# Slot records in two reads, a DRAIN per slot, and a rearranged start in an attention and mixture-of-experts kernel

## The diff under test

The records of slots 4 to 9 are read as one group with a semaphore of their own, those of slots 10 to 27 as a second group behind the loads of the second expert's last four pieces; VectorE's loop is cut at slot 8 so that each part waits for its own group. GpSimd executes a DRAIN at the end of each slot. The expert vectors are loaded later, and VectorE and GpSimd prepare them in attention pairs 14 and 15. The first k is loaded and its high part made by ScalarE, q and k of the second pair are loaded ahead of the values, and TensorE does 20 transposes of the identity before the first scores.

```diff
-AHEAD, LEAST = 2, 3
+AHEAD, LEAST, NEAR = 2, 3, 10
@@ over_slots
-            with eng.Fori(AHEAD, TILES) as s:
+            if near_slot:
+                with eng.Fori(AHEAD, NEAR - 2) as s:
+                    near_slot(s)
+            with eng.Fori(NEAR - 2 if near_slot else AHEAD, TILES) as s:
                 slot(s)
@@ sync
-            load_qk(0, 0)
-            sp.dma_start(gcol[:, 2 * KD:WCH], g_d).then_inc(s_g, 16)
-            sp.dma_start(emb[:], emb_d).then_inc(s_emb, 16)
-            sp.dma_start(tau[:], tau_d.to_broadcast([P, 1])).then_inc(s_tau, 16)
+            load_q(0, 0)
+            load_qk(1, 1)
             for n in range(2):
-                if n > 0:
-                    load_qk(n, n)
                 load_values(n, n)
+                if n == 0:
+                    sp.dma_start(gcol[:, 2 * KD:WCH], g_d).then_inc(s_g, 16)
                 load_chunk(n, n)
             sp.wait_ge(qk_lo, 2)
             load_qk(2, 0)
+            sp.dma_start(emb[:], emb_d).then_inc(s_emb, 16)
+            sp.dma_start(tau[:], tau_d.to_broadcast([P, 1])).then_inc(s_tau, 16)
@@ sync, behind the tables
-            for s in range(4, SCOLS):
+            for s in range(4, NEAR):
                 load_records(s, entry(sp, "row0", s, 0, RECORDS - P), ld_rec[4])
             with sp.If(orders > 1):
                 load_pairs(expert, 2, range(4, SPLITS))
+            for s in range(NEAR, SCOLS):
+                load_records(s, entry(sp, "row0", s, 0, RECORDS - P), ld_rec[5])
@@ gpsimd
-            pool.wait_ge(s_ev, 1)
-            nc.gpsimd.tensor_tensor(emb_s[:, 1:2], emb_s[:, 0:1], pw[0:E, 1:2], ALU.pow).then_inc(s_epow, 1)
-            split_hi(0, 0, 1)
+            pool.wait_ge(ld_qk[0], 48)
+            split_q(0, 0)
+            pool.wait_ge(k0_hi, 1)
+            pool.wait_ge(qk_hi, 1)
+            pool.sem_inc(qk_hi, 1)
             split_hi(1, 1, 1)
@@ gpsimd, pair 14
+                if type(b) is int and c == CH - 2:
+                    pool.wait_ge(s_ev, 1)
+                    nc.gpsimd.tensor_tensor(emb_s[:, 1:2], emb_s[:, 0:1], pw[0:E, 1:2], ALU.pow).then_inc(s_epow, 1)
@@ gpsimd, slots
             def one_slot(s):
                 gather(s + 2)
                 rows_out(s, idx[:, 1:2])
+                pool.drain()
@@ scalar
+            act.dma_start(k_raw[:, 0, :], kT_d[0:1].rearrange("o p s -> p (o s)")).then_inc(s_k0, 16)
             act.wait_ge(s_id, 3)
             nc.scalar.activation(nmax[:, 0:1], ident[:, 0:1], ACT.Exp).then_inc(s_warm, 1)
+            act.wait_ge(s_k0, 16)
+            nc.scalar.activation(k_hi[:, 0, :], k_raw[:, 0, :], ACT.Copy).then_inc(k0_hi, 1)
+            exps(0, [name for name, _, _ in REGIONS])
             act.wait_ge(s_gc, 1)
-            exps(0, [name for name, _, _ in REGIONS])
@@ vector
-            (the four operations on emb at the start; now emb_squares and emb_unit)
+            dve.wait_ge(k0_hi, 1)
+            nc.vector.tensor_tensor(k_lo[:, 0, :], k_raw[:, 0, :], k_hi[:, 0, :].bitcast(F32), ALU.subtract).then_inc(qk_lo, 1)
             q_rest(0, 0)
-            k_rest(0, 0)
@@ vector, dve_body
                 if ahead:
                     q_rest(i + 2, c % 2)
+                elif not last:
+                    emb_squares()
+                else:
+                    emb_unit()
@@ vector, slots
-            def index(s):
+            def index(s, near=True):
                 if type(s) is int:
                     dve.wait_ge(ld_rec[s], 16)
+                elif near:
+                    dve.wait_ge(ld_rec[4], 16 * (NEAR - 4))
                 else:
-                    dve.wait_ge(ld_rec[4], 16 * (SCOLS - 4))
+                    dve.wait_ge(ld_rec[5], 16 * (SCOLS - NEAR))
@@ tensor
+            for n in range(20):
+                T.transpose(ring[:, 0, P * (n % 4):P * (n % 4) + P], ident[:], ident[:])
             pe.wait_ge(qk_lo, 2)
             scores(0, 0, (3, 2, 0))
```

More of the change, by code:

```diff
@@ L205, in build @@
         s_rec = [sem(f"records_scattered{n}") for n in range(len(BATCHES))]
-        ld_rec = [sem(f"slot_records_loaded{n}") for n in range(5)]
+        ld_rec = [sem(f"slot_records_loaded{n}") for n in range(6)]
         x2t_ready = sem("x2_transposed")
@@ L212, in build @@
         s_emb = sem("emb_loaded")
+        s_k0 = sem("first_k_loaded")
+        k0_hi = sem("first_k_hi")
         s_ev = sem("emb_steps")
@@ L325, in wait_reg, with over_slots @@
             eng.sem_inc(passed[eng.engine], 1)
-        def over_slots(eng, used, slot):
-            with eng.Fori(AHEAD, TILES) as s:
+        def over_slots(eng, used, slot, near_slot=None):
+            if near_slot:
+                with eng.Fori(AHEAD, NEAR - 2) as s:
+                    near_slot(s)
+            with eng.Fori(NEAR - 2 if near_slot else AHEAD, TILES) as s:
                 slot(s)
@@ L347, in _, with load_q @@
                 sp.sem_inc(st_ahead[u], 16)
-            def load_qk(n, u):
-                q_of, k_of = (source[bass.ds(n, 1)].rearrange("o p s -> p (o s)") for source in (qT_d, kT_d))
+            def load_q(n, u):
+                q_of = qT_d[bass.ds(n, 1)].rearrange("o p s -> p (o s)")
                 sp.dma_start(q_raw[0:HD, u, 0:SEQ], q_of[0:HD, :]).then_inc(ld_qk[u], 16)
@@ L354, in load_qk @@
                 sp.dma_start(q_raw[HD:P, u, SEQ:QW], q_of[HD:P, 0:BLOCK]).then_inc(ld_qk[u], 16)
-                sp.dma_start(k_raw[:, u, :], k_of).then_inc(ld_qk[u], 16)
+            def load_qk(n, u):
+                load_q(n, u)
+                sp.dma_start(k_raw[:, u, :], kT_d[bass.ds(n, 1)].rearrange("o p s -> p (o s)")).then_inc(ld_qk[u], 16)
             def load_values(n, u):
@@ L485, in _, with split_q @@
             pool.wait_ge(s_const, 2)
-            pool.wait_ge(s_ev, 1)
-            nc.gpsimd.tensor_tensor(emb_s[:, 1:2], emb_s[:, 0:1], pw[0:E, 1:2], ALU.pow).then_inc(s_epow, 1)
+            def split_q(n, u):
+                nc.gpsimd.tensor_scalar(q_hi[:, u, :], q_raw[:, u, :], float(HD) ** -0.5, 1.0, ALU.mult, ALU.mult
+                                        ).then_inc(qk_hi, 1)
             def split_hi(n, u, loads):
-                wait_reg(pool, ld_qk[u], loads * 64)
+                wait_reg(pool, ld_qk[u], loads * 64 - 16 * (1 - u))
                 if not (type(n) is int and n < 2):
                     wait_reg(pool, s_ready, n * NR - NR)
-                for to, raw_tile, scale in ((q_hi, q_raw, float(HD) ** -0.5), (k_hi, k_raw, 1.0)):
-                    nc.gpsimd.tensor_scalar(to[:, u, :], raw_tile[:, u, :], scale, 1.0, ALU.mult, ALU.mult).then_inc(qk_hi, 1)
+                split_q(n, u)
+                nc.gpsimd.tensor_scalar(k_hi[:, u, :], k_raw[:, u, :], 1.0, 1.0, ALU.mult, ALU.mult).then_inc(qk_hi, 1)
             def normalise(n, lo, hi):
@@ L828, in _ @@
             nc.vector.tensor_copy(rec[:, :, 0].bitcast(I32), token[:]).then_inc(s_gm, 1)
-            dve.wait_ge(s_g, 16)
             dve.wait_ge(s_gm, 2)
[L831 to L843, removed]
             def maxes(n, names):
@@ L891, in _, with emb_squares, emb_unit @@
             k_rest(1, 1)
+            dve.wait_ge(s_g, 16)
+            dve.sem_inc(s_gc, 1)
             inverses(0, 1)
             maxes(0, second_group)
+            def emb_squares():
+                dve.wait_ge(s_emb, 16)
+                nc.vector.scalar_tensor_tensor(emb_sq[:], emb[:], 1.0, emb[:], ALU.mult, ALU.mult,
+                                               accum_out=emb_s[:, 0:1]).then_inc(s_ev, 1)
+            def emb_unit():
+                dve.wait_ge(s_epow, 1)
+                dve.wait_ge(s_tau, 16)
+                nc.vector.tensor_scalar(emb_s[:, 2:3], emb_s[:, 1:2], 1e-6, tau[0:E, 0:1], ALU.add, ALU.mult).then_inc(s_ev, 1)
+                dve.wait_ge(s_ev, 2)
+                nc.vector.reciprocal(emb_s[:, 3:4], emb_s[:, 2:3]).then_inc(s_ev, 1)
+                dve.wait_ge(s_ev, 3)
+                nc.vector.tensor_scalar(emb[:], emb[:], emb_s[:, 3:4], None, ALU.mult).then_inc(s_ev, 1)
             def dve_body(b, c, last):
@@ L1233, in y_out, with dve_slot @@
                 nc.vector.tensor_scalar(yrow, OE[:], perm[:, bass.ds(s, 1), 1], None, ALU.mult).then_inc(y_done, 1)
-            def dve_slot(s, order=None, into=None):
+            def dve_slot(s, order=None, into=None, near=False):
                 if order is not None:
@@ L1240, in dve_slot @@
                     split_lo(order, into, (2,))
-                index(s + 2)
+                index(s + 2, near)
                 xt_lo_out(s + 1)
@@ L1312, in _, with one_slot @@
             used = entry(dve, "used", 0, 1, SLOTS)
-            def one_slot(s):
+            def one_slot(s, near=False):
                 split = entry(dve, "split", s, 0, 1)
@@ L1317, in one_slot @@
                     other = entry(dve, "spar", s, 0, 1)
-                    dve_slot(s, order, bass.ds(1 - other, 1))
+                    dve_slot(s, order, bass.ds(1 - other, 1), near)
                 with dve.If(split < 1):
-                    dve_slot(s)
```

(3 more changed lines are left out.)

## What the kernel has to compute

```python
# 1. attention: q, k, v (4, 8, 576, 64), block-causal in blocks of 64
scores = where(block_i >= block_j, q @ k.T / sqrt(64), -1e9)
attn = softmax(scores) @ v                      # -> x (2304, 512)
# 2. dense: w_in (512, 1024), w_out (1024, 512)
h = x @ w_in
solu = h * softmax(h)
x = (layer_norm(solu) * g_ln) @ w_out
# 3. experts: expert_emb (8, 512), w1 (8, 512, 1024), w2 (8, 1024, 512)
logits = unit(x) @ unit(expert_emb).T / tau
expert_idx = argmax(logits); gate = softmax(logits)[expert_idx]
out[mask_e] = gate * (relu(x[mask_e] @ w1[e]) @ w2[e])
```

## The kernel as it stood

| | |
|---|---|
| profiled execution | 709.21 us, span 707.5 us, mean granted TensorE clock 0.973 |
| busy | TensorE 654.7 us (93%), VectorE 450.5, ScalarE 325.5, GpSimd 218.8 |
| chain of waits | TensorE 82%, VectorE 5%, the sync queue 4%, issue 4% |
| 456.00 to 469.10 us | TensorE busy 0.00 us, granted clock 0.59 |
| 469.10 to 481.00 us | TensorE busy 11.81 us, granted clock 0.88 |
| 481.00 to 494.00 us | TensorE busy 13.00 us, granted clock 1.00 |
| first q pieces | issued at 1.05, 1.70, 2.32 us; first k at 2.96 us |
| first splits | q_hi 7.83 us (0.72 long), k_hi 8.53 (0.66), q_lo 9.39 (0.80), k_lo 10.12 (0.74) |
| load of q, k, a pair of expert weight chunks | 2.7 to 3.0, 3.1 and 4.8 us from issue to landing |

### One profiled run, no edit

How to read it: one execution, slowest core, us unless ns; L and a number is a source line. 1 busy time by engine, 2 the same in 40 slices (tenths; PEclk the granted TensorE clock), 3 DMA queues, 4 the chain that set the end, 5 groups by cost and what they waited for, 6 DMA issues and landing times.

```text
span 707.5 us, 14790 instructions
## 1 busy us (share of the span) xinstructions
PE 654.7 (93%) x4245; PEld 531.6 (75%) x4246; DVE 450.5 (64%) x1057; ACT 325.5 (46%) x699; POOL 218.8 (31%) x306
## 2 busy tenths in 40 slices
PE   2999999999899999999999898649999979999993
PEld 2888888888688888878888676538788767778782
DVE  5898989887338989899999855343222277273221
ACT  2777777777244444444444641422122265162120
POOL 3766576665011312221153433111111111111111
PEclk9999999999999999999999999969999998999998
DMA  6233433431300101010132232253111177140110
GB/s 164 83 100 116 129 104 94 127 99 44 120 30 31 60 30 59 30 60 31 46 91 102 82 99 100 82 197 101 44 44 44 44 259 248 64 149 30 44 45 24
DMA packets 33575, 61.01 MB, mean 86 GB/s; under 512 B 9713, under 2 KB 10865, under 8 KB 33410
## 3 DMA queue, kind: packets, MB, share of 16 engines
q1 hardware_dynamic: 29602, 50.06, 22.3%
q0 software_dynamic: 3936, 10.51, 4.6%
HBM read 47.24 MB, written 13.84 MB: 86 GB/s over the span
## 4 chain that ended last, share of the span: by engine, by line
PE 82%; DVE 5%; SPq 4%; issue 4%; ACT 2%; DMA 1%; POOL 0%; DVEq 0%; ACTq 0%; POOLq 0%
PE OE L1558 14%; PE H L1444 14%; PE HE L1558 13%; PE OUT L1454 12%; PE ring L1358 7%; PE O L1373 7%; PE S L1347 6%; PE HTP L1552 2%; PE TR L1474 2%; PE S L1340 2%; SPq L317 2%; SPq L427 1%; PE XTP L1536 1%; DMA raw<-in_w 1%; DVE wx L1207 1%
## 5 line engine op out<-in xcount | busy, mean ns | idle before, releaser
L1558 PE MATMUL OE<-wx,t_hi 128*128 (+1 forms) x320 | 105.0, 410 | 16.7 <-DVE t_lo L1226 15.6
L1558 PE MATMUL HE<-wx,x_hi 128*128 (+1 forms) x320 | 104.3, 408 | 1.2 <-DVE x_lo L1221 0.9
L504 POOL TENSOR_SCALAR prob<-prob,rinv 128x512 f32<-128x512 f32 (+2 forms) x144 | 84.4, 605 | 60.0 <-DVE rinv L857 60.0
L611 ACT ACTIVATE prob<-S,nmax 128x512 f32<-128x512 f32 (+2 forms) x144 | 77.8, 561 | 32.6 <-DVE nmax L849 32.6
L1454 PE MATMUL OUT<-wx,t_hi 128*128 128x512 f32 x288 | 90.7, 396 | 1.0 <-DVE t_lo L954 1.0
L964 DVE SCALAR_TENSOR_TENSOR dot<-x,emb_b 128x512 bf16<-128x512 f32 x120 | 90.7, 791 | 0.0
L1444 PE MATMUL H<-wx,x_hi 128*128 128x512 f32 x288 | 82.4, 409 | 2.2 <-DVE x_lo L924 1.9
L1558 PEld LDWEIGHTS OE<-wx,t_hi 128*128 128x128 f32 x320 | 58.0, 191 | 29.1 <-issue 17.8
L849 DVE TENSOR_REDUCE nmax<-S 128x1 f32<-128x512 f32 (+2 forms) x144 | 65.7, 510 | 11.1 <-PE S L1350 10.6
L1558 PEld LDWEIGHTS HE<-wx,x_hi 128*128 128x128 f32 x320 | 58.0, 190 | 18.2 <-issue 7.3
L747 ACT ACTIVATE scr<-HE 128x512 f32<-128x512 f32 x40 | 23.9, 597 | 103.0 <-PE HE L1558 102.0
(11 more groups left out here) (200 smaller groups left out, 1187.6 us busy)
## 6 DMA issues: line engine op xcount, KB each, us to landing
raw<-in_w SPq DMA_DIRECT2D x40, 512.0 KB, 4.8
k_raw<-in_kT SPq DMA_DIRECT2D x16, 288.0 KB, 3.1
x_rows<-x SPq DMA_DIRECT2D x18, 256.0 KB, 2.3
vm<-in_v_main SPq DMA_DIRECT2D x16, 256.0 KB, 2.5
wraw<-in_w_moe SPq DMA_DIRECT2D x16, 256.0 KB, 3.1
x_rows_ahead<-x SPq DMA_DIRECT2D x14, 256.0 KB, 2.1
q_raw<-in_qT SPq DMA_DIRECT2D x16, 144.0 KB, 3.0
q_raw<-in_qT SPq DMA_DIRECT2D x16, 128.0 KB, 2.7
```

The lines of the kernel that those rows point to most:

```text
L504: nc.gpsimd.tensor_scalar(p, p, rinv[:, r:r + 1], 1.0, ALU.mult, ALU.mult).then_inc(norm_done, 1)
L611: nc.scalar.activation(prob[:, POFF[name]:POFF[name] + width], scores_of(name), ACT.Exp, bias=nmax[:, r:r + 1], accum_out=psum_[:, r:r + 1 ...
L1558: mm = T.matmul(to, x[:, k, :], wx[:, bass.ds(par, 1), part, chunk, :].rearrange("p o n -> p (o n)"), start=(first and n == 0), stop=(last ...
```

## Measured

The kernel now needs 3.7% less time.

The changed kernel takes 683.51 us (median of 4 runs, 681.51 to 685.33) against 710.14 us before (now the median of 4 runs, 708.29 to 711.23): a ratio of 0.9627, 95% interval 0.9591 to 0.9663, or 26.6 us less. The profiled execution takes 683.08 us, its span is 681.4 us, so 26.1 us of span have gone. The forecast was 692.0 us with a range of 688 to 698: the direction was right, the gain was 1.4 times as large as forecast.

What follows compares the result with a forecast made beforehand. The prediction took TensorE to bound the kernel in attention and the slots. It summed 14.6 us at the third slot, 4.2 us at the start and nothing elsewhere to 18.8 us gained, forecasting 692.0 us, range 688 to 698.

Steps and rivals of the forecast that it cites:

- The wait for the records: Third slot: six reads land before VectorE's index copy, so TensorE's 14.00 us standstill goes; net gain 14.6 us.
- the slow clock after it: Third slot, after the gap: 12 products took 4.33 us; 1.6 us of this come back.
- the last weight pieces in slot 3: ScalarE must split the second expert's last pieces, landing near 461, before serving the next slot: about 1 us lost.
- The start: Kernel start: without the expert vectors' load and power, TensorE begins by 7.8 instead of 11.01 us; 4.2 us gained together.
- the first products would run at the full clock: Kernel start: the first scores, 1.65 us for six, run at full clock; about 1 us more gained.
- The expert vectors' preparation in the last pairs: Last two attention pairs: the preparation falls into VectorE's slack and changes the time by nothing.
- The DRAIN: Each slot: it sits in front of 5.02 us in which GpSimd waits anyway; effect nothing.
- The side that the forecast feared: Slots: DRAIN outlasts GpSimd's slack, gather late, 18 slots wait 1.5 us each, 27 us, about 719 us; slower given 0.02.

## Review

### Why the prediction was right in direction and too small

The main cause of the measured 26.6 us (710.14 to 683.51 us) is the third slot. Before, VectorE's index copy waited 14.92 us for 24 slot records read one after another, each costing the sync queue 1.09 us, and TensorE stood still for 14.00 us behind it. With six reads in the first group the copy waits for nothing. Splitting the reads in two groups alone, on the kernel before, took the time from 707.42 to 693.02 us (ratio 0.9787). The rearranged start and the DRAIN, an instruction of GpSimd at the end of each slot, bring the rest. The forecast was 18.8 us, and the larger part of what it missed is the DRAIN.

- **The wait for the records: right.** The forecast was 14.00 us of idle time, 1.6 us for the slow clock after it, less 1 us for the last weight pieces in slot 3: 14.6 us. Measured over slots 2 and 3 it is 42.58 - 27.45 = 15.1 us, with 0.40 us of idle TensorE in slot 3 where 1 us had been taken off. The 0.5 us of difference is within what single profiles differ by here. The clock's part agrees with the Trainium skill, "TensorE: Matmul & The Clock Gate", Part 1: the array runs at 1.2 GHz after idling and at 2.4 GHz when busy. The records' gap shows it: twelve products took 4.33 us right behind it, and 21 took 4.83 us later.
- **The start: right in its mechanism, one term small.** The forecast was 4.2 us: 3.2 us of earlier start and 1 us because the first products would run at the full clock. TensorE was to begin its scores at 7.8 us in place of 11.01 and did so at 7.78. Of what follows I counted 1 us; the first pair's output came 5.1 us earlier and not 4.2, so this term measured 1.9 us. The slow clock came back before: over 18 to 26 us it was 0.79 there and 1.00 after, and I had counted only the first six products. The term is not steady. The rearranged start alone gave 4.8 us in its profile, but the changed kernel with a single DRAIN ahead of the slots, which has the same start, was only 2.8 us ahead, because TensorE's clock was 0.50 from 13 to 18 us, the lower of its two levels. Both had waited equally long for exponentials just before (2.11 us), so the wait alone doesn't decide it. By the times the start alone is worth 5.9 us of 708.70 (ratio 0.9926, interval 0.9906 to 0.9947).
- **The expert vectors' preparation in the last pairs: right.** The attention outputs are 5.12 to 5.16 us ahead from the first pair to the last, so it costs nothing.
- **The DRAIN: wrong, and this is the step that failed.** The forecast put it at nothing. I looked only at what a DRAIN could hold up inside a slot, found GpSimd waiting 5.02 us anyway, and wrote "nothing" for it. Inside the slot that is so: GpSimd still waits 5 us before each gather with it, and the regular slots are 12.6 us long with and without it. But it acts on the end of the kernel. The stretch from the last scatter's issue to the end of the span was 8.9 us and became 4.4 us. Without the DRAIN the changed kernel has 8.9 us again (689.28 us against 707.42, ratio 0.9742); with the DRAIN alone the kernel before falls from 708.70 to 704.36 us, and the stretch to 4.5 us. I had never read the 8.9 us at the end of the trace before, in which no engine is busy. The change without its DRAIN gained 18.1 us, close to the 18.8 us forecast for the whole. How much the DRAIN is worth by the times is less sharp: 4.3 us added alone (ratio 0.9947, interval 0.9927 to 0.9968), and some 8 us by the ratios with and without it in the changed kernel, each uncertain by 0.4%. The traces give 4.4 to 4.5 us both times.
- **The side that the forecast feared** (a DRAIN that makes each gather late, 719 us) did not come about, as GpSimd still waits 5 us before each gather with the DRAIN in place.
- **1.6 us belong to no part.** After a pause of 1.92 us ahead of the dense part, TensorE's clock was 0.68 for 5.4 us in the profile before and 1.00 in the one after. The record groups alone, whose code up to there is that of before, were 1.28 us ahead at that place too, and the DRAIN alone 0.20 us. Of eight profiles, all with this pause, four show 0.68 and four 1.00, and kernels with the old and with the new start are among both. It is a difference between executions as far as is shown. How often each of the two falls in the timed runs is not known.

In numbers: forecast 14.6 + 4.2 + 0 = 18.8 us; in the traces 15.1 + 5.1 + 4.5 = 24.7 us, plus 1.6 of the clock, less 0.9 in slot 1, plus 0.7 over the later slots, 26.1 us of span. With the 4.5 us of the DRAIN the forecast would have been 687.5 us; the measured 683.51 us lie 4.0 us below that. The profiles show 2.8 us of them: 0.9 at the start, 0.5 in slots 2 and 3, 1.6 by the clock and 0.7 in the later slots, less 0.9 in slot 1.

The tail, the stretch from the end of the last scatter's issue to the end of the span, grows with the transfers that GpSimd has issued since its last DRAIN. It is 4.4 to 4.5 us with none (a DRAIN in every slot, three kernels), 7.0 us with 36 (a single DRAIN ahead of the slot loop) and 8.8 to 9.2 us with all 60 (no DRAIN, four kernels). That is about (8.9 - 4.4) / 60 = 0.075 us each; the middle value had been forecast as 7.1 us from the two ends, and it is the only one between them. The last scatter's landing, 2.6 to 3.0 us after its issue in every kernel, is not what grows. Of the transfers' kind the Trainium skill, "DMA: Bandwidth & Descriptors", section "SWDGE vs HWDGE vs iDMA", says that for a transfer issued from GpSimd, software on GpSimd writes the descriptors into rings. That fits a debt which only GpSimd has to settle. That is a guess: no run here shows what is done in those microseconds, or that transfers of the other queues have no such part.

### What to carry to other kernels

Read the last stretch of a trace, from the last instruction to the end of the span, as a term of its own: where GpSimd has issued many transfers, try a DRAIN where it waits anyway. Here it took 4.5 us off the end, 0.075 us for each of 60 transfers, and cost nothing in the slots. A group of small reads behind one semaphore costs the sum of its issues, so the first reader should wait only for those that it needs. What an instruction costs where it stands is half of the question; the other half is what it leaves undone for the end.

### What had not been expected of the hardware

- The tail's growth with the count of GpSimd's transfers since its last DRAIN, above (three points: none, 36 and 60).
- The clock after a pause of TensorE is not the same from one execution to the next: with the same pause of 1.92 us it was 0.68 in four profiles and 1.00 in four others, worth 1.6 us. In the first pair a similar difference was worth 2.4 us between two kernels with the same instructions up to there (first output at 25.46 and 27.83 us). A term that comes from the clock needs several executions, not one profile.
- The granted clock in a profile's rows can miss a slow start. Without the 20 transposes the rows give 1.00 from 13 to 18 us, yet TensorE did 24 instructions in those 5.00 busy us, as many as the kernel whose rows give 0.50. The durations of equal products (0.80 against 0.50 us) tell the two apart.
- Slot 1, which waits for its gathered rows beside four loads of expert weights, was 14.3 to 14.4 us long in all three profiles with 24 reads in one group, and 15.3, 16.2, 16.7, 17.3 and 18.5 us in the five with two groups. TensorE could use the gathered rows 4.8 to 4.9 us after the gather began in the former and 5.7 to 7.4 us in the latter. The orders issued by the sync queue up to there are the same in both, so the cause stays open, and that the groups cause it isn't shown. If they do, they give back 1 to 4 us of what they win in slot 2.
